# Attention V blocks sent without their overlaps and copied on chip; w_out split on ScalarE and VectorE alone; extra identity products between stages

## The edit

The host sends for each head 32 rows of V (25 blocks side by side) and 8 memory rows, in four transfers of a group; the 24 rows of each window that lie in the next block are copied on chip, from rows 0 to 23 of the next block, by GpSimd for the first head and by VectorE for the second. The keys of a window now stand ahead of the memory keys. The first two of the six weight slots are refilled, with blocks of w2, in quarters as the first expert products pass over them. The scaling and splitting of w_out, four of whose eight blocks GpSimd did, is now all on ScalarE and VectorE. TensorE gets 21 products of the identity with 256 columns of constants, whose results nobody reads, at several waits, and two of the four parts of the last logits product move ahead of the last turn of the attention's result.

```diff
-                sp.dma_start(vW[:, g % 2].rearrange("p c d -> p (c d)"), v_dram[g]).then_inc(v_in[g % 2], 16)
+                for hh in range(2):
+                    rows = slice(hh * KEYS, hh * KEYS + CHUNK)
+                    sp.dma_start(vW[rows, g % 2].rearrange("p c d -> p (c d)"), v_dram[g, hh, 0:CHUNK])\
+                        .then_inc(v_in[g % 2], 16)
+                    rows = slice(hh * KEYS + WIN, (hh + 1) * KEYS)
+                    sp.dma_start(vW[rows, g % 2, 0:NC].rearrange("p c d -> p (c d)"),
+                                 v_dram[g, hh, CHUNK:CHUNK + NM, 0:NC * (D + 1)]).then_inc(v_in[g % 2], 16)
...
-            for n in range(RS + 4, 2 * E):
+            for c in range(DC):
+                if c < DC - 1:
+                    sp.wait_ge(w_part, c + 1)
+                else:
+                    sp.wait_ge(w_used, 2)
+                for n in (RS + 4, RS + 5):
+                    cols = slice(c * F1, (c + 1) * F1)
+                    sp.dma_start(slots[slot_of[n]][:, cols], w2[n - E, :, cols]).then_inc(w_loaded[n], 16)
+            for n in range(RS + 6, 2 * E):
...
+            def spread_v(g):
+
+                pool.wait_ge(kw_set, 2 * min(g + 3, G))
+                if g >= G - 2:
+                    pool.wait_ge(x_kept, g - 1)
+                pool.wait_ge(v_in[g % 2], 64 * (g // 2 + 1))
+                pool.tensor_copy(vW[CHUNK:WIN, g % 2, 0:NC, :], vW[0:WIN - CHUNK, g % 2, 1:NC + 1, :])\
+                    .then_inc(v_first, 1)
+                pool.wait_ge(v_first, g + 1)
...
+                pool.tensor_copy(kW[:, g % 2, :, 0:WIN], windows).then_inc(kw_set, 1)
+                pool.tensor_copy(kW[:, g % 2, :, WIN:KEYS],
                                  qk[:, g % 2, S + KW - NM:S + KW].unsqueeze(1).to_broadcast([P, NC, NM]))\
                     .then_inc(kw_set, 1)
+                if g >= 2:
+                    spread_v(g - 2)
                 if g >= 3:
                     keep(g - 3)
-            for g in range(G - 3, G):
-                keep(g)
+            spread_v(G - 2)
+            keep(G - 3)
+            spread_v(G - 1)
+            keep(G - 2)
+            keep(G - 1)
...
-            for c in range(W_DVE, FC2):
-                pool.wait_ge(wout_in[c // (FC2 // 2)], 16)
-                pool.tensor_scalar(wraw[:, c, :], wraw[:, c, :], g_sb[:, c:c + 1], None, ALU.mult)\
-                    .then_inc(w_scaled, 1)
             pool.wait_ge(h_ready, 1)
             stage(2, 0)
-            for c in range(W_DVE, FC2):
-                pool.wait_ge(w_scaled, c - W_DVE + 1)
-                pool.wait_ge(w_high, c + 1)
-                pool.tensor_tensor(Wl[:, c, :], wraw[:, c, :], Wh[:, c, :].bitcast(F32), ALU.subtract)\
-                    .then_inc(w_low_pool, 1)
...
-                    if c < W_DVE:
-                        act.wait_ge(wout_in[c // (FC2 // 2)], 16)
-                        act.activation(Wh[:, c, :], wraw[:, c, :], ACT.Copy, scale=g_sb[:, c:c + 1])\
-                            .then_inc(w_high, 1)
-                    else:
-                        act.wait_ge(w_scaled, c - W_DVE + 1)
-                        act.activation(Wh[:, c, :], wraw[:, c, :], ACT.Copy).then_inc(w_high, 1)
+                    act.wait_ge(wout_in[c // (FC2 // 2)], 16)
+                    act.activation(Wh[:, c, :], wraw[:, c, :], ACT.Copy, scale=g_sb[:, c:c + 1]).then_inc(w_high, 1)
...
+                if 0 <= it - 1 < G:
+                    g = it - 1
+                    dve.wait_ge(v_in[g % 2], 64 * (g // 2 + 1))
+                    dve.tensor_copy(vW[KEYS + CHUNK:KEYS + WIN, g % 2, 0:NC, :],
+                                    vW[KEYS:KEYS + WIN - CHUNK, g % 2, 1:NC + 1, :]).then_inc(v_second, 1)
...
-                    w_lows(1, W_DVE - 1)
+                    w_lows(1, 3)
                 elif isinstance(i, int) and i == 1:
                     low(1, 0, 0)
-                    w_lows(W_DVE - 1, W_DVE)
+                    w_lows(3, 5)
                     product(1, 1)
                     centre(1, 1)
                     low(1, 1, 0)
+                    w_lows(5, FC2)
...
-            def turn_x(slot):
+            def turn_x(slot, v_left=None):
 
                 for t in range(T):
+                    if t == T - 1 and v_left is not None:
+                        pe.wait_ge(p_out, v_left)
+                        pe.wait_ge(v_first, v_left)
+                        pe.wait_ge(v_second, v_left)
                     last = pe.transpose(psum[:, 6 + t // 4, t % 4 * P:(t % 4 + 1) * P], xc[:, slot, t, :], ident)
                 last.then_inc(x_turned, 1)
 
-            def wait_pv(g, p, loads):
+            def wait_pv(g):
 
                 pe.wait_ge(p_out, g + 1)
-                pe.wait_ge(v_in[p], loads)
+                pe.wait_ge(v_first, g + 1)
+                pe.wait_ge(v_second, g + 1)
...
+                        if grp == 0 and c < DC - 1:
+                            last.then_inc(w_part, 1)
...
+            def turning(times):
+
+                for _ in range(times):
+                    pe.matmul(psum[:, 7, 0:2 * P], ident, fixed[:, 0:2 * P], start=True, stop=True)
...
+                if n == 2 * E - 2:
+                    turning(3)
...
+                        turning(1 + 2 * (c // (FC1 // 2)))
...
+            turning(2)
...
+            turning(1)
...
+                    if isinstance(i, int) and i == 1:
+                        turning(9)
```

More of the change, by code:

```diff
@@ L29, in program @@
     KEYS = NM + WIN
+    VROW = (NC + 1) * (D + 1)
     KW = LEFT + S + RIGHT + NM
@@ L48, in program @@
     assert HP == DC and KEYS == 64 and D == 64 and P == 4 * NS and DC == 4 and E == 8 and T == 6
-    assert tuple(qk_dram.shape) == (G, P, S + KW) and tuple(v_dram.shape) == (G, P, NC * (D + 1))
+    assert tuple(qk_dram.shape) == (G, P, S + KW) and tuple(v_dram.shape) == (G, 2, CHUNK + NM, VROW)
     ctx = ExitStack()
@@ L94, in program @@
             ("qk", [P, 2, S + KW], F32), ("kW", [P, 2, NC, KEYS], F32),
-            ("vW", [P, 2, NC, D + 1], F32), ("Z", [P, 2, T, 2, KEYS], F32), ("PT", [P, T, P], F32)])
+            ("vW", [P, 2, NC + 1, D + 1], F32), ("Z", [P, 2, T, 2, KEYS], F32), ("PT", [P, T, P], F32)])
         assert end <= A + 3 * SLOT
@@ L133, in program @@
         v_in = [sem(f"v_in{i}") for i in range(2)]
+        v_first, v_second = sem("v_first"), sem("v_second")
         consts_set, kw_set = sem("consts_set"), sem("kw_set")
@@ L156, in program @@
         w_used = sem("w_used")
+        w_part = sem("w_part")
         h1_relu, h1_turned, h1_picked, z_filled = sem("h1_relu"), sem("h1_turned"), sem("h1_picked"), sem("z_filled")
@@ L162, in program @@
         win_in = [sem(f"win_in{n}") for n in range(2)]
-        w_scaled, w_low_pool = sem("w_scaled"), sem("w_low_pool")
-        W_DVE = 4
         wout_in = [sem(f"wout_in{h}") for h in range(2)]
@@ L204, in wait_weight @@
                 pe.wait_ge(w_first, 16 * PIECES)
+            elif n in (RS + 4, RS + 5):
+                pe.wait_ge(w_loaded[n], 16 * DC)
             else:
@@ L290, in _ @@
             pool.memset(cst[:, 1:2], 1e-6).then_inc(slot_out, 1)
-            for n, value in enumerate((1.0 / F2, -0.5), 2):
-                last = pool.memset(cst[:, n:n + 1], value)
-            last.then_inc(consts_set, 1)
+            pool.memset(cst[:, 2:3], 1.0 / F2).then_inc(l_out, 1)
+            pool.memset(cst[:, 3:4], -0.5).then_inc(consts_set, 1)
             pool.wait_ge(consts_set, 2)
+            def spread_v(g):
[6 more added lines that the diff above has]
+                pool.wait_ge(v_first, g + 1)
             def keep(g):
@@ L308, in _ @@
                 windows = bass.AP(keys.tensor, keys.offset, [keys.ap[0], [CHUNK, NC], [1, WIN]])
-                pool.tensor_copy(kW[:, g % 2, :, NM:KEYS], windows).then_inc(kw_set, 1)
-                pool.tensor_copy(kW[:, g % 2, :, 0:NM],
+                pool.tensor_copy(kW[:, g % 2, :, 0:WIN], windows).then_inc(kw_set, 1)
+                pool.tensor_copy(kW[:, g % 2, :, WIN:KEYS],
                                  qk[:, g % 2, S + KW - NM:S + KW].unsqueeze(1).to_broadcast([P, NC, NM]))\
                     .then_inc(kw_set, 1)
+                if g >= 2:
+                    spread_v(g - 2)
                 if g >= 3:
                     keep(g - 3)
-            for g in range(G - 3, G):
-                keep(g)
+            spread_v(G - 2)
[3 more added lines that the diff above has]
+            keep(G - 1)
             def stage(i, p):
@@ L435, in _ @@
                 act.activation(Mst[:, n * 512:(n + 1) * 512], psum[:, 4 + n, :], ACT.Copy).then_inc(m_high, 1)
-            prepare(0, W_DVE + 1)
+            prepare(0, 4)
             def exponential(i, p):
@@ L450, in tile @@
                     exponential(1, 1)
-                    prepare(W_DVE + 1, FC2)
+                    prepare(4, FC2)
                 if h and not first:
@@ L538, in _ @@
```

(41 more changed lines are left out.)

## The program it belongs to

```python
for c in range(S // 32):                       # 24 chunks, 4 batches x 8 heads, D = 64
    k_ctx = k[:, :, max(0, 32*c - 16) : min(S, 32*c + 40)]
    s = q_c @ concat(mem_k, k_ctx).T / 8;  a = softmax(s)      # 64 keys
    out_c = a @ concat(mem_v, v_ctx)
x = out as [3072, 512]                          # token rows, heads side by side
logits = x @ phi                                # soft mixture, 32 slots, 8 experts
slot_in = softmax(logits, axis=0).T @ x
slot_out[e] = relu(slot_in[e] @ w1[e]) @ w2[e]  # 512 x 1024 and 1024 x 512
x = softmax(logits, axis=1) @ slot_out
h = x @ w_in;  u = h * softmax(h);  ln = (u - mean(u)) / std(u) * g_ln
out = ln @ w_out                                # [3072, 512]
```

## The kernel as it stood

| what | before |
|---|---|
| median of 3 runs | 352.44 us (351.62 to 354.99) |
| profiled execution | 352.93 us, span of its profile 350.8 us |
| busy share of the span | PE 86%, DVE 52%, ACT 44%, POOL 30% |
| DMA | 70.08 MB; q/k 16 x 784 KB, V 16 x 780 KB, w1 pieces 24 x 512 KB |
| mean granted TensorE clock | 0.961 |

### Profiler output for the unedited kernel

One profiled execution on the slowest core, in us unless ns is written; L12 is line 12 of the kernel. 1 busy time (PEld: TensorE's weight loads), 2 busy tenths in 40 slices (PEclk: granted clock), 3 DMA queues, 4 the chain that ended last, 5 costly groups with the idle time before them and its releaser, 6 DMA issues.

```text
span 350.8 us, 11160 instructions
## 1 busy us (share of the span) xinstructions
PE 300.3 (86%) x4588; PEld 220.3 (63%) x4588; DVE 182.8 (52%) x292; ACT 155.9 (44%) x264; POOL 103.9 (30%) x233
## 2 busy tenths in 40 slices
PE   1158699698888779994839999999999999999996
PEld 1147577376565423520336888888888888888884
DVE  0425556376363375000197766765775776677550
ACT  1113355255435411400184657556556655655641
POOL 4113432434331000000098332432342242233220
PEclk9999789899999989999678999999999999999999
DMA  7938999999998989999700010010011001001101
GB/s 307 382 126 298 422 379 414 385 330 415 418 354 311 433 377 377 432 417 402 289 0 2 32 60 30 30 60 30 30 39 51 30 30 60 30 30 50 40 32 60
DMA packets 14607, 70.08 MB, mean 200 GB/s; under 512 B 1536, under 2 KB 1664, under 8 KB 12928
## 3 DMA queue, kind: packets, MB, share of 16 engines
q1 hardware_dynamic: 14592, 69.87, 50.7%
HBM read 63.58 MB, written 6.29 MB: 199 GB/s over the span
## 4 chain that ended last, share of the span: by engine, by line
PE 70%; DMA 12%; issue 5%; DVE 5%; ACT 4%; POOL 3%; SPq 0%; DVEq 0%; POOLq 0%; ACTq 0%
PE psum L916 37%; DMA qk<-in_qk_dram 8%; PE psum L930 6%; PE psum L665 5%; PE psum L835 5%; DMA slot<-in_w_dram 4%; PE psum L746 3%; PE psum L894 3%; PE psum L704 3%; PE psum L689 2%; POOL kW L309 2%; PE psum L673 2%; PE psum L726 1%; PE psum L867 1%; PE psum L880 1%
## 5 line engine op out<-in xcount | busy, mean ns | idle before, releaser
L916 PE MATMUL psum<-Wh,utH 128*128 128x512 f32 x192 | 77.5, 403 | 0.1
L916 PE MATMUL psum<-Wl,utH 128*128 128x512 f32 x192 | 75.2, 392 | 0.0
L916 PE MATMUL psum<-Wh,utL 128*128 128x512 f32 x192 | 75.0, 391 | 0.0
L592 DVE TENSOR_TENSOR utL<-psum,utH 128x512 fp32r<-128x512 f32 x48 | 33.1, 691 | 52.0 <-ACT utH L459 52.0
L443 ACT ACTIVATE e_sb<-psum,negmax 128x1024 f32<-128x1024 f32 x24 | 26.7, 1115 | 37.4 <-DVE negmax L612 37.4
L916 PEld LDWEIGHTS psum<-Wh,utH 128*128 128x128 f32 x192 | 36.3, 189 | 7.7 <-DVE utL L592 0.9
L916 PEld LDWEIGHTS psum<-Wl,utH 128*128 128x128 f32 x192 | 36.2, 188 | 7.8
L916 PEld LDWEIGHTS psum<-Wh,utL 128*128 128x128 f32 x192 | 36.4, 190 | 6.7
L481 DVE TENSOR_REDUCE nmax<-psum 128x12 f32<-128x768 f32 x16 | 15.3, 958 | 42.3 <-PE psum L665 42.3
L352 POOL TENSOR_TENSOR st<-ssq,cst 128x1 f32<-128x1 f32 x24 | 4.5, 189 | 94.4 <-ACT junk L463 94.4
L665 PE MATMUL psum<-kW,qk 64*32 64x64 f32 x1536 | 21.5, 253 | 12.7 <-POOL kW L310 7.1
(11 more groups left out here) (116 smaller groups left out, 417.3 us busy)
## 6 DMA issues: line engine op xcount, KB each, us to landing
qk<-in_qk_dram SPq DMA_DIRECT2D x16, 784.0 KB, 6.8
vW<-in_v_dram SPq DMA_DIRECT2D x16, 780.0 KB, 6.4
ring<-in_w_dram SPq DMA_DIRECT2D x24, 512.0 KB, 7.4
slot<-in_w_dram SPq DMA_DIRECT2D x6, 2048.0 KB, 12.6
ring<-in_w_dram SPq DMA_DIRECT2D x3, 2048.0 KB, 13.6
out_dram<-o_sb SPq DMA_DIRECT2D x24, 256.0 KB, 2.0
slot<-in_w_dram SPq DMA_DIRECT2D x2, 1024.0 KB, 11.9
w_in_sb<-in_w_in_dram SPq DMA_DIRECT2D x2, 1024.0 KB, 16.3
```

The costliest lines, as they stand in the source:

```text
L592: dve.tensor_tensor(utL[:, pp, cs, :].rearrange("p c t -> p (c t)"), psum[:, 4 + half, :], utH[:, pp, cs, :].bitcast(F32).rearrange("p c t ...
L916: last = pe.matmul(psum[:, 6 + p, :], a[:, p, c, :], w[:, c, :], start=(c == 0 and a is utH and w is Wh), stop=(c == FC2 - 1 and w is Wl))
```

## Measured

Run time went up by 6.4%.

| what | before | after |
|---|---|---|
| median of 10 runs | 352.16 us | 378.81 us (372.12 to 383.65) |
| after to before | 1 | 1.0644, 95% interval 1.0580 to 1.0707 |
| profiled execution, span | 352.93, 350.8 us | 372.13, 369.9 us |
| DMA | 70.08 MB | 65.55 MB |

The kernel became slower by 6.4%, outside the range of 337 to 351 us and on the other side. The ratio goes by the fast runs of each kernel alone (the medians of all runs would give 1.076), and the profiled execution after is one of the quickest, so that the traces hold 19 of the 27 us between the medians.

What follows compares the result with a forecast made beforehand. The DMA queue bounds the kernel until about 172 us, TensorE close behind; TensorE bounds the tiles from 190 us. 352.4 - 5.5 (V bytes) - 1.5 (refill) - 2 (clock) + 0.5 gave about 344 us, range 337 to 351.

Steps and rivals of the forecast that it cites:

- The queue bounds the attention: Until about 172 us the DMA queue bounds the kernel: engines busy all the time in the attention, about 400 GB/s.
- A V block falls from 780 to about 504 KB ... that is 0.7 us a group: V transfers in the attention: 0.28 MB less a group, at 406 GB/s 0.7 us a group, 11 us in all.
- TensorE's slack caps it: ... about 5.5 us: In the attention, TensorE's slack limits the gain from fewer V bytes to 0.45 us for 12 groups, about 5.5 us.
- Both fit: On-chip V copies fit beside other work: GpSimd's 1.5 us a group, idle over half the time; VectorE's at most 2 us.
- The strongest way to the other side: VectorE's in-order wait for late V delays division and next maximum: 1 us for 14 groups, about 358 us; over 1% slower: 0.06.
- The rest of the change: Outside the V part: refill by quarters gains 1.5 us, identity products about 2 us; extra w_out work is about paid for.

## Afterwards

### Why the prediction was wrong

The main cause of the 6.4%: V was sent to 32 and to 8 partitions in place of 128, and such transfers pass the full DMA queue much more slowly than their bytes say and slow the packets around them. With the bytes, copies and waits of the change, but V spread over 128 rows in one transfer, the kernel took 351.30 us against the change's 378.81 (0.9944 and 1.0644 of the kernel before); with the narrow transfers alone, and nothing copied after the second group, it took 377.31 us. The number of transfers is not it: 780 KB in four transfers of 128 rows, with no copies, took 353.92 us, against 350.06 us in one.

**The queue bounds the attention: right.** Its engines were busy nearly all the time from 40 to 120 us, before and after (share 0.92 to 1.03), and that is how the loss came through: slower packets in a full queue made the attention longer.

**"A V block falls from 780 to about 504 KB ... that is 0.7 us a group": the step that failed.** The bytes fell as said, and I divided them by the old rate of 406 GB/s. The rate depended on the shape of the transfer. A packet here is one row, moved by one DMA engine. A V row of 6500 bytes took 448 ns in 32 rows, where the same row in a transfer of 128 took 266 and one of 6240 bytes before the change 251. The packets of q/k and w1 beside it went from 252 to 321 and from 170 to 237 ns. An estimate for a group from these: V, 64 rows of 448 ns and 16 of 402 ns over 16 engines, 2.2 us, where 128 rows of 251 ns had taken 2.0 us; q/k, 128 rows of 69 ns more, 0.55 us; 1.5 w1 pieces, 192 rows of 67 ns more, 0.8 us. Together 1.5 us more a group where the forecast had 0.7 us less, 24 us over 16 groups. The first expert products, which follow the attention, began 21.4 us later, before and after (start, us, what):

```profile
125.77 8.65 PE psum L835 x64
```

```profile
147.12 8.77 PE psum L866 x64
```

Against the kernel before, most of the loss is on the neighbours, not on V itself.

The Trainium skill, page SBUF - State Buffer, section "Door 1: The DMA port swizzle", says that DMA bandwidth depends on how many of the 16 ports of SBUF the partitions reach, that 32 partitions reach eight of them, and by its table rows 56 to 63 reach two. The trace agrees on the direction, 448 for 266 ns in 32 rows; the 8-row packets took 402 ns, 1.6 times the 251 ns of the wide ones, where the ratio of ports by that table gives an estimate of eight times. The kernel without the 8-row transfers took 363.75 us, not the 350 to 358 us estimated by that rule. The ports themselves no run here shows, and none tells the number of rows from their place or from how the engines divide them: what makes a narrow packet slow stays open.

**"TensorE's slack caps it: ... about 5.5 us": no such gain was seen.** The forecast let 5.5 of the 11 us of saved bytes reach the time, since TensorE is nearly as busy as the queue. With the saved bytes in 128 rows the kernel took 351.30 us, with all bytes 354.29 us, both with the copies; by the ratios to the kernel before (0.9944 and 1.0009) that is 2.3 us, with intervals that overlap. Without copies and with 780 KB it took 350.06 us. So the idea shows no gain here even with a good spread.

**The copies: "Both fit" was wrong in size.** They fit by busy time, but cost up to 4.2 us: 354.29 us with copies and 813 KB in one transfer, against 350.06 us without copies and 780 KB (some 1.3 us of it are the 32 KB more, at 400 GB/s). GpSimd's copy was priced at 1.5 us and took a median of 2.21 us in the change, VectorE's at most 2 us and took 0.97 us.

**The strongest way to the other side had the direction right, and the size and the mechanism wrong.** It was VectorE's in-order wait for a late V block, 1 us for each of 14 groups, and gave 358 us. The time was 378.81 us. That wait is in the trace, 24.8 us of it from 40 to 110 us, and on the chain. But the wait is the late landing, seen from VectorE: with no copies it moved to GpSimd's keys (49.6 us for q/k) and the time stayed at 377.31 us; with the copies kept and V in 128 rows it fell to 8.5 us.

**The rest of the change: right in sum.** Refill by quarters, identity products and the split of w_out on two engines were put at 1.5 + 2 - 0.5 = 3 us. With the V part alone undone the kernel was 0.85% (0.5 to 1.2%) quicker than before, 3.0 us. In that kernel the clock stood at 1.00 from 160 to 190 us, where it had been at 0.50 between 168 and 172 us. The products with w_in lie in that stretch; before, and with the V part undone (start, us, instruction):

```profile
168.94 3.64 PE L880 MATMUL psum<-w_in_sb,soT 128*32 128x512 f32 x16 [0.38 <-DVE soT L577]
```

```profile
167.66 1.92 PE L896 MATMUL psum<-w_in_sb,soT 128*32 128x512 f32 x16
```

They began 1.3 us earlier and took 1.7 us less, and the four products behind them took 618 for 721 ns each: about the 1.5 and 2 us of the forecast. No run had the refill or the identity products alone, so that these two brought the one and the other is argued, not shown.

### What to carry to other kernels

Price a transfer by its destination rows as well as its bytes: in the full queue here, 80 rows of V in four narrow transfers took more engine time than 128 rows in a wide one, and slowed everything beside them. The price of a transfer in a shared queue is what it does to all packets in flight. A busy DMA share near 1 does not say how much is moved; look at the rate beside it, and at the time of the packets. When a new wait stands on the chain, ask first whether its producer got slower, and test by taking the waiting work away.

### What the runs showed of the hardware

GpSimd's copy of 24 rows by 1560 values took 1.48 us at the least and a median of 2.21 us in the change, where VectorE's copy mostly starts 0.1 us earlier; VectorE's took a median of 0.97 us, and 1.90 us in a case where GpSimd's had started first. Two instances, from the timelines of the change and of the run with copies kept and 128 rows (start, us, instruction, idle time before it):

```profile
63.49 0.97 DVE L507 COPY vW<-vW 24x1560 f32<-24x1560 f32 x1 [3.08 <-DMA vW<-in_v_dram]
63.59 2.22 POOL L318 COPY vW<-vW 24x1560 f32<-24x1560 f32 x1 [0.78 <-DMA vW<-in_v_dram]
```

```profile
62.91 1.49 POOL L312 COPY vW<-vW 24x1560 f32<-24x1560 f32 x1 [0.99 <-DMA vW<-in_v_dram]
63.33 1.90 DVE L501 COPY vW<-vW 24x1560 f32<-24x1560 f32 x1
```

In the first pair GpSimd's copy is 0.74 us longer than its shortest and ends 1.35 us after VectorE's; in the second VectorE's runs until 65.23, 0.83 us after GpSimd's has ended at 64.40. In either pair the second ends about its own time (1.48 and 0.97 us) after the first has ended: the one that starts second waits. The Trainium skill, page SBUF - State Buffer, section "Who interferes with whom", says that a VectorE copy can run in a mode in which it contends with GpSimd for a shared pair of ports, and that the first to start then holds the pair for its whole instruction while the other is blocked; these rows agree, though the mode itself no run here shows. Two copies handed to two engines so as to run side by side did not.
